# Attention, feed-forward and experts on one core: an earlier request for a set of keys, outputs in halves, another order of the first pass

### Which function is being tuned?

```python
def _attn_ref(q, k, v, beta):
    k_n = k / (np.linalg.norm(k, axis=-1, keepdims=True) + 1e-06)   # B 4, H 8, S 768, D 48
    for t in range(S):
        y[:, :, t] = einsum('bhd,bhde->bhe', q[:, :, t], state)
        v_old = einsum('bhde,bhd->bhe', state, k_n[:, :, t])
        state = state + beta_t * einsum('bhd,bhe->bhde', k_n[:, :, t], v_t - v_old)

def _moe_ref(x, w_in, w_out):      # 3072 tokens of 384, 2048 hidden
    h = x @ w_in
    g = np.maximum(0.01 * h, h)
    return g @ w_out

def _moe2_ref(x, modality_id, w_gate, modality_bias, w1, w2):   # 8 experts of 1024
    logits = x @ w_gate + modality_bias[modality_id]
    e_idx = np.argmax(logits, axis=1)
    ...
    for e in range(E):
        h = np.maximum(x[mask] @ w1[e], 0.0)
        out[mask] = gate_w[mask, None] * (h @ w2[e])
```

### What does the change do?

On SyncE the loads of `moe_w_in` and of the first three tiles of `moe_w_out`, with the clearing of the list, move from slot 10 of pass -2 to the end of slot 14, behind the request for the rows of k of set 1. In `gate_weights` the transposes of those rows stand before tile 12 in place of tile 8. `outputs` is cut in two: four of its eight steps stand ahead of `down`, four behind it. In the first pass the products and masks of q move behind the updates, the outputs ahead, and the splits of `moe_w_in` on ScalarE are divided. On VectorE all but one inverse step of a slot now stand behind the split of g, the steps are distributed over one slot fewer, the transpose of the inverse into `tr` is taken by itself inside slot 4, `scale_v` stands in slot 3 and `take_ranks` earlier in slot 8.

```diff
--- before.py
+++ after.py
@@ -48,8 +48,8 @@
 SB_BASE, SB_END = 16512, 229344
 
 
-INV_AT = {10: (0, 4), 11: (4, 9), 12: (9, 11), 13: (11, 15), 14: (15, 16), 15: (16, 18),
-          0: (18, 20), 1: (20, 23), 2: (23, 26), 3: (26, 29), 4: (29, INV)}
+INV_AT = {10: (0, 4), 11: (4, 10), 12: (10, 12), 13: (12, 16), 14: (16, 17), 15: (17, 18),
+          0: (18, 21), 1: (21, 25), 2: (25, 29), 3: (29, INV)}
 INV_FIRST = {-2: {13: (0, 12), 14: (12, 24), 15: (24, INV)}, -1: {12: (0, 5), 13: (5, 10), 14: (10, 14), 15: (14, 18)}}
 
 
@@ -498,12 +498,15 @@
                         if j == 7:
                             mm.then_inc(to[odd][1], 1)
 
-            def outputs(t, c):
-                for m in range(2):
-                    pe.wait_ge(*is_drained(("QK", t, c, m)))
-                    pe.wait_ge(*is_drained(("U", t, c, m)))
-                to = [fill(("Y", t, c, odd)) for odd in range(2)]
-                for j in range(8):
+            def outputs(t, c, part):
+                if part == 0:
+                    for m in range(2):
+                        pe.wait_ge(*is_drained(("QK", t, c, m)))
+                        pe.wait_ge(*is_drained(("U", t, c, m)))
+                    to = [fill(("Y", t, c, odd)) for odd in range(2)]
+                else:
+                    to = [(att_bank(("Y", t, c, odd)), is_filled(("Y", t, c, odd))[0]) for odd in range(2)]
+                for j in range(4 * part, 4 * part + 4):
                     if not no_state(t, c):
                         for odd in range(2):
                             for hh in range(2):
@@ -554,7 +557,7 @@
                 for odd in range(2):
                     pe.wait_ge(*is_drained(("KK", 0, 1, odd)))
                 for f in range(FT + 1):
-                    if f == FT // 2:
+                    if f == FT - 4:
                         for m in range(4):
                             keys_t(1, m)
                     if f < FT:
@@ -664,14 +667,21 @@
                         merge_p(n + 1, 1)
                     if f == 7:
                         updates(n + 1, 0)
+                        if n < 0:
+                            gram_q(0, 0)
                     if f == 8:
                         old_values(n + 1, 1)
+                        if n < 0:
+                            outputs(0, 0, 0)
+                            outputs(0, 0, 1)
                     if f == 9:
                         updates(n + 1, 1)
-                    if f == 10:
-                        outputs(n + 1, 0)
-                    if f == 11:
-                        outputs(n + 1, 1)
+                        if n < 0:
+                            gram_q(0, 1)
+                            outputs(0, 1, 0)
+                            outputs(0, 1, 1)
+                    if f in (10, 11) and n >= 0:
+                        outputs(n + 1, f - 10, 0)
                     if f == 12:
                         state_sum(n + 1, 1)
                 if n >= 1 and f == (3 if n == TT - 1 else 8):
@@ -698,12 +708,10 @@
                 if cur:
                     if f == 5 and n >= 0:
                         old_values(n + 1, 0)
-                    if f == 6 and n < 0:
-                        gram_q(0, 0)
                     if f == 7:
                         state_sum(n + 1, 0)
-                    if f == 8 and n < 0:
-                        gram_q(0, 1)
+                    if f in (10, 11) and n >= 0:
+                        outputs(n + 1, f - 10, 1)
                 if nxt:
                     if f == (8 if n == -2 else 1) and n != -1:
                         keys_t(n + 2, 0)
@@ -819,6 +827,8 @@
                 for c in range(4):
                     sp.dma_start(wo_all[:, 4 * c:4 * c + 4, 0:DM],
                                  moe_w_out[4 * P * c:4 * P * c + 4 * P, :].rearrange("(f p) d -> p f d", p=P)).then_inc(wt_in[c], 16)
+
+            def load_ff_weights():
                 for m in range(KT):
                     sp.dma_start(wi_raw[:, m, :], moe_w_in[P * m:P * m + P, :]).then_inc(s.wi_in, 16)
                 for f in range(3):
@@ -848,6 +858,8 @@
                     load_rows(q, n + 2)
                 if f == 10 and n == -2:
                     load_weights()
+                if f == 14 and n == -2:
+                    load_ff_weights()
                     clear_list()
                 if n == -1 and f == 10:
                     sp.wait_ge(s.wx_done, 1)
@@ -1170,14 +1182,17 @@
                         copy_u(n + 1, 0, 1)
                         if n < 0:
                             copy_gram(1, 1, 0)
-                            for p in range(1, 2 * KT):
+                            for p in range(1, 4):
                                 split_wi(p)
+                    if f == (8 if n < 0 else 10):
+                        copy_y(n + 1, 0, 0)
+                        copy_y(n + 1, 0, 1)
                     if f == 9:
                         copy_u(n + 1, 1, 0)
                         copy_u(n + 1, 1, 1)
-                    if f == 10:
-                        copy_y(n + 1, 0, 0)
-                        copy_y(n + 1, 0, 1)
+                        if n < 0:
+                            for p in range(4, 2 * KT):
+                                split_wi(p)
                     if f == 11:
                         copy_y(n + 1, 1, 0)
                         copy_y(n + 1, 1, 1)
@@ -1386,9 +1401,11 @@
                     if i == 0:
                         first_rows[0] = c
 
-            def inverse_out(t):
+            def inverse_turned(t):
                 dve.wait_ge(s.inv_ch, steps[0])
                 dve.transpose(tr[:].rearrange("p g c -> p c g"), inv_t[:].rearrange("p i c -> p c i")).then_inc(s.tr_ready, 1)
+
+            def inverse_out(t):
                 dve.transpose(diag[:].rearrange("p g i -> p i g"), inv_t[:]).then_inc(s.tt_ready, 1)
 
 
@@ -1647,10 +1664,12 @@
                 if nxt and f == 15 and n > -2:
                     mask_q(n + 2, 0, 0)
                     mask_q(n + 2, 0, 1)
-                half = 0 if n == -1 and f == 12 else len(inv) // 2
+                half = 0 if n == -1 and f == 12 else min(1, len(inv))
                 for i in inv[:half]:
                     inverse(inv_set, i)
                 if cur:
+                    if f == 4:
+                        inverse_turned(n + 1)
                     if f == 5:
                         copy_x(n + 1, 0)
                     if f == 8:
@@ -1660,22 +1679,26 @@
                 if 0 <= n < TT - 1 and f == 14:
                     split_x(n + 1)
                 if cur:
+                    if f == 3 and n >= 0:
+                        scale_v(n + 1)
                     if f == 5:
                         copy_x(n + 1, 1)
-                        scale_v(n + 1)
+                        if n < 0:
+                            scale_v(0)
                         if n >= 0:
                             sub_w(n + 1, 0, 0)
                             sub_w(n + 1, 0, 1)
                     if f == 6 and n < 0:
+                        copy_gram(1, 0, 1)
+                    if f == 7 and n < 0:
                         mask_q(0, 0, 0)
                         mask_q(0, 0, 1)
-                        copy_gram(1, 0, 1)
                     if f == 7:
                         add_s(n + 1, 0, 0)
                         add_s(n + 1, 0, 1)
                     if f == 8:
                         sub_w(n + 1, 1, 1)
-                    if f == 8 and n < 0:
+                    if f == 9 and n < 0:
                         mask_q(0, 1, 0)
                         mask_q(0, 1, 1)
                 if n == -2 and f in (10, 11):
@@ -1689,6 +1712,8 @@
                 if n == -1 and f == 11:
                     rest_gate_weights()
                     token_biases()
+                if 1 <= n < TT - 1 and f == 8:
+                    take_ranks(n - 1)
                 if nxt and n >= 0:
                     if f == 6:
                         copy_gram(n + 2, 0, 1)
@@ -1718,7 +1743,7 @@
                     rest_g(n + 1, 0)
                 if n >= 1 and f == (2 if n == TT - 1 else 6):
                     choose(n - 1)
-                if n >= 1 and f == (4 if n == TT - 1 else 8):
+                if n == TT - 1 and f == 4:
                     take_ranks(n - 1)
                 if n >= 1 and f == (4 if n == TT - 1 else 9):
                     place(n - 1)
```

### Where does the old version spend its time?

The page is one execution under the profiler, slowest core; times in us unless marked ns, Lnnn a source line. Parts: engine busy times, 40 slices in busy tenths (PEclk is TensorE's granted clock), DMA queues, the critical chain, the costliest instruction groups (busy, mean ns, idle before and its releaser), DMA issues.

```text
span 986.8 us, 26960 instructions
## 1 busy us (share of the span) xinstructions
PE 853.3 (86%) x10528; PEld 754.1 (76%) x10529; DVE 569.4 (58%) x1598; ACT 352.7 (36%) x613; POOL 87.8 (9%) x100
## 2 busy tenths in 40 slices
PE   2377389999999998999989998999979999999972
PEld 2366388888888887888878887788868989889862
DVE  5917898877776877577658851343742333333340
ACT  4254236443543454344524342323411222221230
POOL 1000000000010001000010001010112222121210
PEclk8675689999999999899989998999999999999996
DMA  8920454227317630274114311336141111111122
GB/s 127 332 34 4 72 137 92 68 76 136 67 27 118 118 67 27 80 136 79 27 59 101 77 30 59 73 81 186 41 153 49 32 48 32 48 40 40 38 75 72
DMA packets 148308, 77.92 MB, mean 79 GB/s; under 512 B 112496, under 2 KB 144240, under 8 KB 147824
## 3 DMA queue, kind: packets, MB, share of 16 engines
q1 hardware_dynamic: 143264, 66.59, 30.3%
q0 software_dynamic: 4096, 9.48, 3.1%
q10 hardware_dynamic: 848, 0.39, 0.2%
HBM read 59.30 MB, written 13.21 MB: 73 GB/s over the span
## 4 chain that ended last, share of the span: by engine, by line
PE 68%; DVE 10%; DMA 5%; ACT 5%; SPq 5%; issue 4%; DVEq 0%; POOL 0%; ACTq 0%; POOLq 0%
PE bank L548 17%; PE bank L529 14%; PE bank L640 10%; PE bank L615 10%; PE bank L625 2%; DMA kq_in_rows<-in_k 2%; PE bank L514 2%; SPq L799 2%; PE bank L481 2%; PE bank L510 1%; PE bank L453 1%; PE bank L443 1%; PE bank L464 1%; DMA wo_lo<-wo_lo_d 1%; DVE g_raw L1462 1%
## 5 line engine op out<-in xcount | busy, mean ns | idle before, releaser
L548 PE MATMUL bank<-wo_hi,g_hi 128*128 128x392 f32 x384 | 139.3, 363 | 6.3 <-DVE g_lo L1467 4.6
L548 PE MATMUL bank<-wo_lo,g_hi 128*128 128x392 f32 x384 | 133.4, 347 | 0.0
L548 PE MATMUL bank<-wo_hi,g_lo 128*128 128x392 f32 x384 | 133.2, 347 | 0.0
L1462 DVE SCALAR_TENSOR_TENSOR g_raw<-g_raw 128x512 f32<-128x512 f32 x96 | 66.1, 688 | 115.8 <-ACT g_raw L1099 111.7
L529 PE MATMUL bank<-x_hi,wi_hi 128*128 128x512 f32 x288 | 119.0, 413 | 12.5 <-DVE x_lo L1458 11.8
L1099 ACT ACTIVATE g_raw<-bank 128x512 f32<-128x512 f32 x96 | 57.4, 598 | 186.1 <-PE bank L529 183.7
L529 PE MATMUL bank<-x_lo,wi_hi 128*128 128x512 f32 x288 | 114.8, 399 | 0.0
L529 PE MATMUL bank<-x_hi,wi_lo 128*128 128x512 f32 x288 | 114.5, 398 | 0.0
L1106 ACT ACTIVATE g_hi<-g_raw 128x512 fp32r<-128x512 f32 x96 | 60.7, 632 | 107.5 <-DVE g_raw L1462 104.3
L1467 DVE TENSOR_TENSOR g_lo<-g_raw,g_hi 128x512 fp32r<-128x512 f32 x96 | 66.1, 689 | 32.2 <-ACT g_hi L1106 30.5
L548 PEld LDWEIGHTS bank<-wo_hi,g_hi 128*128 128x128 f32 x384 | 74.2, 193 | 13.2 <-issue 6.9
(11 more groups left out here) (215 smaller groups left out, 1438.2 us busy)
## 6 DMA issues: line engine op xcount, KB each, us to landing
wo_lo<-wo_lo_d SPq DMA_DIRECT2D x80, 196.0 KB, 2.5
w_raw<-in_moe_w SPq DMA_DIRECT2D x6, 1536.0 KB, 8.4
x_rows<-stage SPq DMA_DIRECT2D x6, 770.0 KB
kq_in_rows<-in_k SPq DMA_DIRECT2D x6, 768.0 KB, 7.0
k_raw<-in_k SPq DMA_DIRECT2D x24, 192.0 KB, 4.1
vals<-in_v SPq DMA_DIRECT2D x48, 96.0 KB, 2.8
kq_in_rows<-in_q SPq DMA_DIRECT2D x6, 768.0 KB, 7.0
x_raw<-y_t SPq DMA_DIRECT2D x33, 96.0 KB, 2.4
```

Of the source, the lines that this page charges most:

```text
L548: mm = pe.matmul(acc[i][:, 0:DX], g[f % 2][:, P * i:P * i + P], w, start=(f == 0 and k == 0), stop=(f == FT - 1 and k == 2))
L1462: dve.scalar_tensor_tensor(out=g_raw[f % 2][:], in0=g_raw[f % 2][:], scalar=0.01, in1=g_raw[f % 2][:], op0=ALU.mult, op1=ALU.max).then_inc ...
```

### How long did it take before?

| | |
|---|---|
| median of 3 runs | 989.01 us (988.07 to 992.49) |
| the profiled execution | 988.55 us, span 986.8 us, mean granted clock 0.93 |
| PE busy | 853.3 us (86%) |
| DVE busy | 569.4 us (58%) |
| ACT busy | 352.7 us (36%) |
| POOL busy | 87.8 us (9%) |
| HBM read, written | 59.30 MB, 13.21 MB |

### What happened to the run time?

The edit saved 2.6% of the run time.

The changed kernel takes 965.23 us (median of 8 runs, 961.55 to 966.06) where the kernel before takes 988.89 us (median of 8, 988.07 to 992.49): ratio 0.9744, interval 0.9725 to 0.9764, about 24 us less. The profiled execution was a quick one, 960.5 us with a span of 958.7 us; so differences read from the two traces add up to 28 us and not to 24.

What follows compares the result with a forecast made beforehand. TensorE was taken to bound the dense part (128 to 650 us), transfers and turns between engines the first 128 us. Sum: 989 - 14 - 3 - 7 = 965 us, range 956 to 977.

Steps and rivals of the forecast that it cites:

- The two terms of the start: First 128 us: 14 us from asking for k earlier, and 3 us from the first pass in its new order.
- the term of the dense part: From 128 to 650 us: of TensorE's 27.7 us idle, waits for tr and base mostly go; 7 us counted.
- The early request for k: Start: k lands some 10.5 us earlier, and four more gate-weight tiles shrink landing to merge_x by about 3.5; 14 us.
- The first pass in its new order: First pass: mask_q and gram_q leave between old_values and updates, one output leaves its end; 3 us by an estimate.
- The transpose of 2.15 us ahead of g's low half: Slot 4, dense part: could stall TensorE 1 to 2 us in each of five sets; part of a 996 us case.
- The outputs in halves: Dense part: half outputs, with inverse steps behind g, may shorten the waits for g a little.

### Why the prediction held, and where its terms were off

The main cause of the measured 24 us has two parts. The smaller is the start: the rows of k arrive ahead of the large weights. With that alone the kernel took 982.25 us, where the kernel before took 992.19 us on the same chip: 9 to 10 us. The larger is VectorE's order in the dense part: the inverse of the triangular matrix no longer stands between TensorE and what it needs. With the inverse put back alone, the changed kernel took 983.02 us, 15 to 17 us more than the changed kernel with only its first pass in the old order, which is as fast as the changed kernel itself (966.24 us on the same chip). That is no faster than the start alone.

The forecast of 965 us came out at 965.23 us, and that it came so near is luck. The two terms of the start were 17 us and gave 9 to 10; the term of the dense part was 7 us and gave about 15 by the medians. The errors cancel.

1. *The early request for k is worth 14 us.* The mechanism is right and the size too large. It was forecast that k would land 10.5 us earlier and that four more tiles of the gate weights would fill the wait, for 3.5 us more. k landed 9.8 us earlier (40.28 against 50.06 us), and merge_x, which stands behind the transposes of k in TensorE's order, began 15.3 us earlier (49.47 against 64.77 us). Some 1.7 us of this the forecast did not count: with 2.3 us of idle ahead of them in place of 14.6 us, the transposes of k ran at 2.4 GHz, in 2.00 in place of 3.67 us. But merge_x ended only 11.0 us earlier. Right after its fifth product TensorE stopped for 3.72 us where it had stopped for 0.74, and the rest ran in 3.51 in place of 2.15 us, at 1.2 GHz: 3.0 + 1.35 us given back. What the forecast left out is the traffic that now runs beside merge_x. A 16 KB transfer of instructions began at 50.4 us by its record in the trace, 3.0 us after the first of the 128 products ahead of merge_x, where it had begun 0.8 us after it. The large weights filled the transfer engines until 49.4 us, and then the rows of q of set 1, which are asked for once k is transposed. With these rows asked for later the stop was 0.60 us; that run reached merge_x 2 us later, when the weights too had landed, so the share of each is open. The Trainium skill ("Runtime: NRT & Kernel Launch", section "Instruction fetch mechanics") says that crossing such a 16 KB boundary is "mostly hidden". This case's trace agrees in the size of the blocks and not in the cost: 3.72 us were open.

   The start also varies from kernel to kernel. In the six traces that have the early request, with q's rows not held back, the first x_lo (the split input of the first feed-forward pass) came at 98.8 to 102.4 us, against 108.9 us before.

2. *The first pass in its new order is worth 3 us.* This step failed: it is worth nothing that the runs can tell. With the old order put back alone the kernel took 966.24 us, the same. From the end of merge_x to the first x_lo the new order took 41.8 us, the old one 41.0 us (before), 41.8 us (the start alone) and 42.6 us (put back). The likely reason is that the forecast counted what left the middle of the chain and not what arrived at its end: the product and the mask of q of the second chunk stood ahead of the second update and now stand ahead of the last output, where TensorE waits 2.3 us for the mask.

3. *The dense part is worth 7 us.* Too low: TensorE's idle time in four passes fell by 12.8 us. The waits for the transpose (4.4 us there) and for the ranks (3.3 us) went, as was said. Those for the low half of g fell from 3.5 to 0.8 us and the pauses inside outputs from 9.7 to 7.2 us, 5.2 us together, which had been taken for "a little"; the pauses vary by themselves, and were 8.3 us with the start alone, where the outputs are untouched. Another 4.4 us of busy time went in the profiled execution. That is what is left of two opposite parts, by an estimate: TensorE ran at 1.2 GHz for 10 in place of 27 us, worth 8 us, and the outputs in halves took 3 us of it back (item 5). That execution was about 5 us quicker than the median, so not every run has all of this. The ranks moved earlier are 3.2 us of idle by themselves (968.12 us with them put back).

4. *The transpose of 2.15 us ahead of g's low half could stall TensorE by 1 to 2 us in each set.* It did not. It begins while ScalarE makes the high half of g and holds the low half back by only 1.4 us. In four passes TensorE waits once, for 0.8 us, for the low half, and not at all for the transpose.

5. *The outputs in halves may help a little.* This was wrong in sign. With outputs whole the changed kernel took 957.43 us, ratio 0.9673 against 0.9744: the halves cost about 7 us, which the rest of the change more than pays for.

### What carries over to other kernels?

Where several large loads are queued at once, the first to be asked for should be the one whose consumer others wait for; then look at what the earlier consumer triggers, since its follow-up transfers may collide with something small and urgent. Take the parts of a change back one by one even when the whole is a gain: here the kernel was 7 us faster without one of them. When work in a chain is reordered, sum what now stands ahead of the last link, not what left the middle. On an engine that feeds the bottleneck in two steps with a partner between them, put independent work into that gap, in pieces no longer than the slack of the consumer.

### What did the runs show of the hardware?

- TensorE can stop in straight code with no semaphore to wait for, beside a transfer of its instructions: 3.72 us with the transfer engines full (DMA share 0.84 from 47 to 57 us), 0.60 to 0.74 us with them idle, at the same product of merge_x. That instructions are what it lacks is inferred, from the 16 KB transfer that each of these traces has there.
- Long series of short products (contraction of 48 or 64, about 0.1 us for eight in steady flow) show pauses of 0.2 to 1.6 us with no semaphore behind them: 9.7 us over four passes before, 7.2 after, 5.5 with outputs whole.
- Such series of pauses were mostly followed by a fall of TensorE from 2.4 to 1.2 GHz. Over the four passes of four traces (before, changed, inverse put back, outputs whole) the clock fell in 10 of the 11 sets that had three pauses or more in their outputs, and in none of the four that had one or two. The 512-column product went from 0.40 to 0.63 us. Falls followed single waits too: after the 1.1 us waits for `tr` in the kernel before the clock fell once in four, after the 1.5 us waits with the inverse put back three times in four, for 3 to 7 us each time. The Trainium skill ("TensorE: Matmul & The Clock Gate", section "What's actually happening") has the same two levels.
